# Three-stage attention, experts and MLP kernel: the last stage's first pass in another order, the second matrix's sums made earlier, half of the late slopes moved

**Profiler page.** One profiled execution on the slowest core, in us unless ns is written; L12 is line 12 of the kernel. 1 busy time (PEld: TensorE's weight loads), 2 busy tenths in 40 slices (PEclk: granted clock), 3 DMA queues, 4 the chain that ended last, 5 costly groups with the idle time before them and its releaser, 6 DMA issues.

```text
span 1415.6 us, 26910 instructions
## 1 busy us (share of the span) xinstructions
PE 1316.4 (93%) x9044; PEld 1196.4 (85%) x9045; DVE 903.6 (64%) x1397; ACT 684.2 (48%) x1226; POOL 389.3 (28%) x396
## 2 busy tenths in 40 slices
PE   8999899999899999997988988998969999999978
PEld 7888688888788888877977987888969999999878
DVE  7899742234645253475776776777777676767765
ACT  6887521123423232253665665665644454544553
POOL 3563111112211112121000000000165656565443
PEclk9999999999999999998999999999989999999999
DMA  7884541125575162432333424342456444344241
GB/s 269 287 279 156 180 162 44 37 75 193 171 239 184 67 220 76 156 91 64 111 112 102 126 92 120 110 124 109 132 178 194 146 121 133 119 148 131 91 89 31
DMA packets 148204, 193.52 MB, mean 137 GB/s; under 512 B 25536, under 2 KB 98240, under 8 KB 147648
## 3 DMA queue, kind: packets, MB, share of 16 engines
q1 hardware_dynamic: 140896, 172.41, 38.4%
q0 software_dynamic: 6112, 19.93, 4.2%
q10 hardware_dynamic: 1152, 0.66, 0.2%
HBM read 125.07 MB, written 67.37 MB: 136 GB/s over the span
## 4 chain that ended last, share of the span: by engine, by line
PE 62%; DVE 15%; issue 10%; ACT 5%; DMA 4%; POOL 3%; DVEq 1%; ACTq 0%; SPq 0%; POOLq 0%
PE ps_p L405 9%; PE ps_p L407 9%; PE ps_p L406 9%; PE ps_h L405 5%; PE ps_h L407 5%; PE ps_h L406 5%; PE ps_y L405 5%; PE ps_y L407 5%; PE ps_y L406 4%; DVE gb L1637 3%; PE ps_hT L1960 2%; DMA acts<-gb 2%; DVE a_lo L1630 2%; DVE yT L1594 1%; ACT gb L1097 1%
## 5 line engine op out<-in xcount | busy, mean ns | idle before, releaser
L405 PE MATMUL ps_p<-b_hi,w_hi 128*128 128x272 f32 x896 | 267.1, 298 | 52.7 <-ACT part L1084 33.9
L405 PE MATMUL ps_p<-w_hi,a_hi 128*128 128x256 f32 x952 | 271.2, 285 | 25.0 <-DVE a_lo L1630 23.7
L407 PE MATMUL ps_p<-w_hi,a_lo 128*128 128x256 f32 x952 | 269.8, 283 | 0.0
L406 PE MATMUL ps_p<-w_lo,a_hi 128*128 128x256 f32 x952 | 269.1, 283 | 0.0
L407 PE MATMUL ps_p<-b_hi,w_lo 128*128 128x272 f32 x896 | 261.8, 292 | 0.0
L406 PE MATMUL ps_p<-b_lo,w_hi 128*128 128x272 f32 x896 | 261.3, 292 | 0.0
L405 PEld LDWEIGHTS ps_p<-b_hi,w_hi 128*128 128x128 f32 x896 | 172.3, 192 | 63.6 <-ACT part L1084 39.1
L405 PEld LDWEIGHTS ps_p<-w_hi,a_hi 128*128 128x128 f32 x952 | 181.9, 191 | 28.1 <-DVE a_lo L1630 27.7
L406 PEld LDWEIGHTS ps_p<-w_lo,a_hi 128*128 128x128 f32 x952 | 182.0, 191 | 0.0
L407 PEld LDWEIGHTS ps_p<-w_hi,a_lo 128*128 128x128 f32 x952 | 181.8, 191 | 0.0
L1630 DVE TENSOR_TENSOR a_lo<-gs,a_hi 128x512 fp32r<-128x512 f32 x136 | 110.8, 831 | 104.9 <-ACT a_hi L1118 104.8
(11 more groups left out here) (279 smaller groups left out, 2666.7 us busy)
## 6 DMA issues: line engine op xcount, KB each, us to landing
acts<-gb SPq DMA_DIRECT2D x128, 272.0 KB, 2.1
stage<-in_moe_w SPq DMA_DIRECT2D x32, 1024.0 KB, 5.5
gq<-acts SPq DMA_DIRECT2D x64, 512.0 KB, 4.8
xN_all<-in_xN SPq DMA_DIRECT2D x8, 1024.0 KB, 6.1
rows_x<-xrow SPq DMA_DIRECT2D x32, 256.0 KB, 2.7
out_rows<-orow SPq DMA_DIRECT2D x16, 512.0 KB, 5.7
yz<-rows_y SPq DMA_DIRECT2D x30, 256.0 KB
xs_all<-in_xT SPq DMA_DIRECT2D x7, 1024.0 KB, 6.6
```

The costliest lines, as they stand in the source:

```text
L405: pe.matmul(out, s_hi, m_hi, start=start, stop=False, skip_group_check=resumed)
L406: pe.matmul(out, s_hi, m_lo, start=False, stop=False, skip_group_check=resumed)
L407: return pe.matmul(out, s_lo, m_hi, start=False, stop=stop, skip_group_check=resumed)
```

**Starting point.**

| | before |
|---|---|
| time, median of 3 (lowest to highest) | 1415.76 us (1415.29 to 1415.88) |
| the profiled execution: its own time, its span | 1417.38 us, 1415.6 us |
| PE busy | 1316.4 us, 93% of the span |
| DVE, ACT, POOL busy | 903.6, 684.2, 389.3 us (64%, 48%, 28%) |
| first pass, PE matmuls of 272 columns | 2688, started from 633.7 to 1039.8 us |
| second pass, PE matmuls of 256 columns | 2856, started from 1040.2 to 1410.7 us |
| PE busy from 750 to 800 us, with clock | 43.66 of 50 us, 1.00 |
| PE busy from 1050 to 1100 us, with clock | 38.47 of 50 us, 0.90 |
| PE busy from 1200 to 1250 us, with clock | 50.00 of 50 us, 1.00 |

**Computes.**

```python
def _moe_ref(x, expert_emb, tau, w1, w2) -> np.ndarray:
...
        h = np.maximum(x[mask] @ w1[e], 0.0)
        out[mask] = gate_w[mask, None] * (h @ w2[e])
...
def _moe2_ref(x, w_in, w_out, alpha) -> np.ndarray:
    h = x @ w_in
    g = np.maximum(h, 0.0) + alpha * np.minimum(h, 0.0)
    return (g @ w_out).astype(np.float32)
```

**Modification.** In the experts, VectorE makes w_out's sums too, four more subtractions of 128 x 512 at the end of each of the first four experts, from blocks that SyncE loads; they are kept in DRAM (`sums_o`) and loaded beside w_out in the last group, and `sums_out` on GpSimd is gone. The groups' order of copies, rectifies, additions and slopes on ScalarE and VectorE, and the order of stores, is written out anew, with rectifies of one half at a time between the copies; the loads of the second pass are issued at other points. In the last group the first half (h = 0) is now rectified and sloped at once, like in the groups before, and `rectify_out` and `slope_out` treat only the second half.

```diff
+        sums_o = nc.dram_tensor("sums_o", (NP, P, 4, DM // 2), F32).ap()
...
+        blocks_o = late_w[2].rearrange("p (a i d) -> p a i d", a=2, i=4)
...
+                for i, (h, d) in enumerate(((0, 1), (1, 0), (1, 1), (0, 0))):
+                    sp.dma_start(blocks_o[:, :, i, :], WO[:, h, bass.ds(2 * k, 2), d * DM // 2:(d + 1) * DM // 2])\
+                      .then_inc(raw_loaded, 16)
 
             def store_sums(k):
-                wait_apart(sp, sums_made, k + 1)
+                wait_apart(sp, sums_made, 2 * k + 2)
                 for i in range(4):
                     sp.dma_start(sums_w[i][:, :, bass.ds(k * (FH // 4), FH // 4)], sum_w[:, i, :, :])\
...
+                sp.dma_start(sums_o[bass.ds(2 * k, 2)].rearrange("a p i d -> p a (i d)"),
+                             blocks_o.rearrange("p a i d -> p a (i d)")).then_inc(sums_stored, 16)
+                wait_apart(sp, sums_stored, 80 * k + 80)
...
-            def store_acts(g, c, done=None):
-                for h in (1, 0):
-                    wait_apart(sp, (acts_made if done is None else done)[h], g * NP + c + 1)
-                    sp.dma_start(acts[bass.ds(g, 1)].rearrange("a p (h f) t -> (a p) h f t", h=2)[:, h, c, :],
-                                 gb[c % 4][:, h, :]).then_inc(acts_stored[h][c % 4], 16)
+            def store_acts(g, c, h, done=None):
+                wait_apart(sp, acts_made[h] if done is None else done, g * NP + c + 1)
+                sp.dma_start(acts[bass.ds(g, 1)].rearrange("a p (h f) t -> (a p) h f t", h=2)[:, h, c, :],
+                             gb[c % 4][:, h, :]).then_inc(acts_stored[h][c % 4], 16)
 
...
+                if c < 2:
+                    sp.wait_ge(w_lo_ready, E * CH + 1)
+                else:
+                    sp.wait_ge(wo_lo_ready, 4 * (c - 2) + 4)
                 sp.dma_start(raw_o[c % 2][:], WO[:, :, c, :]).then_inc(raw_o_loaded[c % 2], 16)
+                if c < 2:
+                    sp.wait_ge(w_lo_ready, E * CH + 2)
+                sp.dma_start(sum_o[c % 2][:], sums_o[c]).then_inc(raw_o_loaded[c % 2], 16)
...
-            for c in range(NP - 2, NP):
-                store_acts(B - 2, c)
-            for c in range(NP):
-                if c + 2 < NP:
-                    sp.wait_ge(wo_lo_ready, 4 * c + 4)
-                    load_out(c + 2)
-                if c == 6:
-                    for i in range(2):
-                        for h in range(2):
-                            sp.wait_ge(acts_stored[h][i], 16 * (1 + B * NP // 4))
-                        load_acts(0, 1, i)
-                store_acts(B - 1, c, (c12_ready, c2_ready))
+            store_acts(B - 2, NP - 2, 1)
+            store_acts(B - 1, 0, 1, c2_ready)
+            store_acts(B - 2, NP - 1, 0)
+            load_out(2)
+            store_acts(B - 2, NP - 1, 1)
+            store_acts(B - 1, 1, 1, c2_ready)
+            store_acts(B - 1, 0, 0)
+            store_acts(B - 1, 2, 1, c2_ready)
+            load_out(3)
+            store_acts(B - 1, 1, 0)
+            store_acts(B - 1, 3, 1, c2_ready)
+            store_acts(B - 1, 2, 0)
...
+            load_out(7)
+            for i in range(2):
+                for h in range(2):
+                    sp.wait_ge(acts_stored[h][i], 16 * (1 + B * NP // 4))
+                load_acts(0, 1, i)
+            store_acts(B - 1, 7, 1, c2_ready)
+            sp.wait_ge(wo_lo_ready, 4 * NP - 4)
+            load_acts(0, 2, 0)
             sp.wait_ge(wo_lo_ready, 4 * NP)
-            for j in (2, 3):
-                for h in range(2):
-                    load_acts(0, j, h)
+            load_acts(0, 2, 1)
+            for h in range(2):
+                load_acts(0, 3, h)
+            store_acts(B - 1, 6, 0)
+            store_acts(B - 1, 7, 0)
...
-            def sums_out(c):
-
-                raw, sums = raw_o[c % 2], sum_o[c % 2]
-                b11, b12, b21, b22 = raw[:, 0, 0:DM // 2], raw[:, 0, DM // 2:DM], raw[:, 1, 0:DM // 2], raw[:, 1, DM // 2:DM]
-                pool.wait_ge(raw_o_loaded[c % 2], 16 * (c // 2 + 1))
-                if c >= 2:
-                    pool.wait_ge(wo_lo_ready, 4 * c - 4)
-                pool.tensor_tensor(sums[:, 3, :], b12, b11, ALU.subtract).then_inc(sum_o_made, 1)
-                pool.tensor_tensor(sums[:, 0, :], b22, b12, ALU.subtract).then_inc(sum_o_made, 1)
-                pool.wait_ge(sum_o_made, 4 * c + 1)
-                pool.tensor_tensor(sums[:, 2, :], b22, sums[:, 3, :], ALU.subtract).then_inc(sum_o_made, 1)
-                pool.wait_ge(sum_o_made, 4 * c + 3)
-                pool.tensor_tensor(sums[:, 1, :], b21, sums[:, 2, :], ALU.subtract).then_inc(sum_o_made, 1)
-
...
-                for c in range(NP):
-                    copy_first(g, c, P1)
-                    if c == 0 and begun:
-                        high(g, P7)
-                    if c < 2 and begun:
-                        rectify(g - 1, NP - 2 + c, 1)
-                    for k, h in early.get(c, ()):
-                        rectify(g, k, h)
-                    if c == NP - 1:
-                        high(g + 1, P1)
-                        high(g + 1, P2)
-                    copy_first(g, c, P6)
-                    if c < 2 and begun:
-                        rectify(g - 1, NP - 2 + c, 0)
-                    for k, h in late.get(c, ()):
-                        rectify(g, k, h)
-                    if c == NP - 1:
-                        high(g + 1, P3)
-                        high(g + 1, P6)
-                        high(g + 1, P4)
-                    copy_first(g, c, P7)
-                high(g + 1, P5)
+                if begun:
+                    high(g, P4)
+                copy_first(g, 0, P1)
+                if begun:
+                    high(g, P5)
+                    high(g, P7)
+                copy_first(g, 0, P6)
+                if begun:
+                    rectify(g - 1, NP - 2, 1)
+                    rectify(g - 1, NP - 1, 0)
+                copy_first(g, 0, P7)
+                copy_first(g, 1, P1)
...
+            def rectify_out(s, j, t0):
+
                 act.wait_ge(g_loaded[j], 32 * B + (256 if s >= 4 * B else 0))
                 if s > 4 * (B - 1):
-                    act.wait_ge(sloped, f0 - 8)
-                act.activation(neg_o[h][:, :, t0:], gq[j][h][:, :, t0:], ACT.Relu, scale=-1.0).then_inc(rectified_o, 1)
-                act.activation(gq[j][h][:, :, t0:], gq[j][h][:, :, t0:], ACT.Relu).then_inc(rectified_o, 1)
+                    act.wait_ge(sloped, 4 * (s - 4 * (B - 1)))
+                act.activation(neg_o[:, :, t0:], gq[j][1][:, :, t0:], ACT.Relu, scale=-1.0).then_inc(rectified_o, 1)
...
+            out_high(5, 1)
+            acts_high(0, 0, P2, 32)
+            out_high(5, 2)
+            acts_high(0, 0, P6, 32)
+            out_high(5, 3)
+            rectify(B - 1, 6, 0)
+            acts_high(0, 0, P7, 32)
+            copy_first(B - 1, 7, P6)
+            out_high(6, 0)
+            out_high(6, 1)
+            acts_high(0, 0, P4, 32)
...
+                        dve.wait_ge(s1_made, 2 * e + 1)
                         dve.tensor_tensor(sum_w[:, 1], sum_w[:, 0], raw_w[:, 0], ALU.subtract).then_inc(s2_made, 1)
-                        dve.wait_ge(s2_made, e + 1)
+                        dve.tensor_tensor(b11_o, b12_o, b11_o, ALU.subtract).then_inc(s1_made, 1)
+                        dve.wait_ge(s2_made, 2 * e + 1)
                         dve.tensor_tensor(sum_w[:, 3], raw_w[:, 1], sum_w[:, 1], ALU.subtract).then_inc(sums_made, 1)
+                        dve.wait_ge(s1_made, 2 * e + 2)
+                        dve.tensor_tensor(b12_o, b22_o, b12_o, ALU.subtract)
+                        dve.tensor_tensor(b22_o, b22_o, b11_o, ALU.subtract).then_inc(s2_made, 1)
+                        dve.wait_ge(s2_made, 2 * e + 2)
+                        dve.tensor_tensor(b21_o, b21_o, b22_o, ALU.subtract).then_inc(sums_made, 1)
 
...
+                second_half(g, 2)
+                first_quarter(g, 3)
+                slope(g, 0, 1)
+                sum_y(g + 1, 0)
+                fourth_sum(g, 3)
+                second_quarter(g, 3)
+                slope(g, 2, 0)
+                slope(g, 1, 1)
+                sum_y(g + 1, 1)
+                first_quarter(g, 4)
+                second_half(g, 3)
+                slope(g, 2, 1)
+                fourth_sum(g, 4)
...
+            def slope_out(s, j, t0):
+
+                dve.wait_ge(rectified_o, 2 * (s - 4 * (B - 1)) + 2)
                 for k in range(4):
-                    f = h * NP + 4 * (j % 2) + k
-                    dve.scalar_tensor_tensor(out=gq[j][h][:, k, t0:], in0=neg_o[h][:, k, t0:], scalar=less_alpha[:, f:f + 1],
-                                             in1=gq[j][h][:, k, t0:], op0=ALU.mult, op1=ALU.add).then_inc(sloped, 1)
+                    f = NP + 4 * (j % 2) + k
...
+            fourth_sum(B - 1, 6)
+            out_low(4, 3)
+            slope(B - 1, 5, 0)
+            second_half(B - 1, 6)
```

(255 more changed lines are left out.)

302 lines of the change are left out of this document (145 added, 157 removed).

**After the run.** Run time went down by 5.3%.

| | before | after |
|---|---|---|
| median (lowest to highest), us | 1415.53 (1414.37 to 1415.88) | 1339.80 (1338.72 to 1340.05) |
| ratio, 95% interval | | 0.9465 (0.9448 to 0.9481) |
| profiled span, us | 1415.6 | 1338.0 |
| start of the first pass | 633.7 | 638.2 |
| first pass | 406.5 | 345.9 |

A forecast was written before the change was run, and what follows sets the result against it. The prediction took TensorE, with holes from waits, to bound the last stage. Its terms, 20 + 9 + 5 - 5 - 1 = 28 us won, gave 1388 us, with a range of 1370 to 1408 us.

The forecast's parts named there:

- The step that failed: First pass: putting rectifies of alternating halves between copies wins 20 of TensorE's 38.7 us of waits for ScalarE's copies.
- The last group: Last group of the first pass: 8 slopes, 16 rectifies and more loads beside the splits lose 1 us on TensorE.
- The wait at the second step: Second pass: loading acts before the last splits, without GpSimd's sums of w_out, wins 9 of an 11.1 us wait.
- The late slopes: Second pass: 12.6 us of short waits, many next to late slopes; half of those slopes goes, 5 us won.
- The experts: Experts: VectorE's 16 more subtractions, 11.6 us in bursts of 2.9 us, cost TensorE perhaps half, 5 us.
- The way to the other side: Groups: fixed order brings new waits, all 20 us stay; last group and experts lose 18 against 14, 1420 us; slower 0.09.

**Why the prediction was wrong.**

The direction was right, and so was the engine that the first pass waited for; the time, 1388 us (1370 to 1408), was not: 1339.80 us. 28 us were forecast and 75.7 came.

**The main cause.** ScalarE and VectorE ran in a ring in each group of the first pass. There was one buffer for the negatives, so a rectify on ScalarE waited for the slope before it on VectorE; that slope stood behind an addition and a transpose, and the addition needed ScalarE's last copy; and ScalarE's next copy, that of the product P6, on which TensorE goes on, stood behind the rectify. The ring set the length of a middle group, 50.1 us. The new order takes it apart, and TensorE then sets the length, 42.0 us. With the new order put into the groups 0 to 6 alone the kernel took 1360.64 us, 54.7 us less; with the old order and nothing but a second buffer for the negatives it took 1360.45 us, 54.9 us less.

**The step that failed: 20 us of the 38.7 us of copy waits taken as won in the first pass.** The mechanism was named, the size was a guess at how much of a wait an order can win. The first pass won 60.6 us: 48.5 in the six middle groups, 11.5 in the first and 0.5 in the last.

In the six middle groups all of the 35.1 us of recorded waits went, and 13.4 us more. A wait costs TensorE more than is recorded: one of 1.82 us cost 2.09, counted from matmul start to matmul start. Over the six groups 34 waits of 35.1 us are recorded, but the 2016 matmuls took 300.7 us, 48.7 us more than at 0.125 us each. How much there was to win stood in the trace of before: ScalarE is busy about 30 and VectorE 36 us of 50, so neither needs more than TensorE, and a group took 50.0 us at clock 1.00 and at 0.97, which a length set by TensorE would not do. The right question was what floor is left once the ring is cut. Between two waits the matmuls started 0.125 us apart, which makes 42.0 us for 336 (an estimate; 42.0 was measured), and 6 x (50.1 - 42.0) = 49 us to win in these groups.

The first group stood in no term: the waits were added up from 690 us on, behind it. Its 11.5 us are in part the same ring: 6.9 us were won by the order of groups 0 to 6 alone. The other 4.6 us go with shorter waits for the low parts of its tokens (9.5 us with that order alone, 5.6 after). GpSimd's sums of w_out, put back, cost 1.7 us here: VectorE's sums of the tokens take 0.72 us each without them and up to 1.26 beside them. The last 2.9 us go with the rest of the change (VectorE makes the token sums in another order there too); no run takes that apart.

**The last group: 1 us lost was forecast, 0.5 us was won (46.7 to 46.2 us).** About right, but as the balance of two larger terms. The eight slopes and sixteen rectifies taken in lengthen it by 2.2 us (44.1 us without them). That GpSimd no longer makes w_out's sums there is worth more in the new order: with these put back on GpSimd it took 52.4 us.

**The wait at the second step (11.1 us in one piece, 10 us into the second pass): 9 us forecast, 9 us won, but not by the cause named.** In the first 30 us of the second pass TensorE made 143 matmuls before and 221 after; at 0.1176 us each (595 in 70 us, in the steady part) that is 9.2 us. The prediction put it down to the late load of the acts. That load moved ahead by itself won nothing (1416.71 us): w_out's last block arrived as late, and needed a load of 4.05 us, sums on GpSimd and four splits. The other reason given, that GpSimd has no sums of w_out any more, isn't borne out either: with these back on GpSimd in the kernel after TensorE waited 2.6 us at the second step, and the second pass was no longer (347.4 us), though the last group before it was, by 6.2 us, and the rest may have caught up there. What is left is the new order in which w_out's blocks are loaded and split; no run takes that order alone. The chain of waits shows one way back, the one that ended last, and a second one of nearly its length stood behind it. With w_out's blocks early, the load of the acts does count: put late again in the kernel after it cost 4.8 us.

**The late slopes: 5 us forecast, about 11 came.** With both halves late again the kernel after takes 1351.04 us, 11.2 us more, and the second pass grows by 13.0 us. The forecast took 5 of 12.6 us of waits as won for half of the slopes. With both halves late TensorE's waits in the last steps are 14.1 us, with one half 5.6, so the first half to go is worth more than half of them. Why is not shown; a likely reading is that the helper engines are just over what TensorE leaves them in these steps, so that a wait grows only from there on. Here too a wait costs more than is recorded; how the rest of the 13.0 us splits was not worked out.

**The experts: 5 us lost was forecast, 4.5 came, by a narrower cause.** It was to be half of every burst of subtractions. It is one place: at the end of expert 2, VectorE waited 3.4 us for a load and then made the four subtractions (2.8 us), and TensorE's wait grew from 3.8 to 9.7 us. With the subtractions moved to the ends of experts 0, 1, 3 and 4 it was 3.8 us again and the kernel took 1334.21 us, 4.8 us less than the kernel after beside it. The other bursts made TensorE wait nowhere that shows.

**The way to the other side**, that the fixed order would bring new waits and leave 1420 us, did not come about: over the six middle groups no wait of TensorE was recorded.

In sum, +4.5 (experts) - 60.6 (first pass) - 21.9 (second pass) + 0.4 (end) = -77.6 us between the profiled spans, 1415.6 and 1338.0.

**What to carry to other kernels.**

Where two helper engines wait for each other in each turn of a loop and none is busy all the time, don't price the waits one by one: work out what the next limit allows (here TensorE's matmuls at the spacing that they have between two waits) and take a large part of the difference; here one cut link of the ring gave all of it. Count every turn, the first too, and measure what a wait costs from start to start. Take the turns at the loop's own boundaries: equal parts of the whole hide a longer first turn. A loop whose turns keep their length while TensorE's clock varies isn't bound by TensorE. Before crediting an earlier load with a wait, follow every input of the waiting instruction, not only the one in the chain of waits, and before charging work on another engine, look for the one place where that engine has no slack.

**What the runs showed of the hardware.**

- VectorE's subtractions of two SBUF operands get slower beside GpSimd's. A pair of splits of 128x512 took 1.29 us with GpSimd at rest and 3.43 us beside its sums of 128x512, in the run with the load of the acts moved ahead alone; there the earlier load brought these sums beside the splits on which TensorE waited. The Trainium skill, page "SBUF — State Buffer", section "Who interferes with whom", says that "A DVE instruction with two SBUF inputs contends with a GpSimd instruction that reads SBUF"; by that rule, the trace agrees.
- A wait of TensorE costs more than its recorded length. In the first pass of the kernel before, behind a recorded wait of 1.82 us the first matmul took 0.39 us instead of 0.29, and the next started 0.23 us behind it instead of 0.125. At the second step the clock adds to it: the granted clock was 0.70 from 1050 to 1060 us, almost all of it in the gap of 11.1 us, and 0.79 from 1060 to 1070. In the run with both slopes late, behind a gap of 2.8 us, matmuls of 256 columns went mostly 0.21 us apart until 999.7 us and 0.12 us from 999.88 us on. The granted clock there was 0.64 from 995 to 999.6 us, much of that stretch at the lower of the clock's two levels (1.2 GHz), and 1.00 (2.4 GHz) from 1000 to 1010 us. The chain of waits of that run shows the step (start, us, what):

```profile
999.06 0.21 PE ps_p L407
999.27 0.21 PE ps_p L408
999.49 0.21 PE ps_p L409
999.70 0.18 PE ps_p L407
999.88 0.12 PE ps_p L408
```
